# Weights in timed pieces, query loads ahead of the moves, routing in two parts, and unused matmuls in the first substitution

## The diff under test

- Weights: the three 3 MB weight matrices were issued whole from ScalarE's queue at the start. They now go over the sync queue in pieces (six halves of 128 rows, or four quarters), each waiting for the one two before it.
- Queries: the queries of group g+2 are loaded as soon as the first half of the outputs of g+1 is done, before the twenty moves of the output and not after them.
- The first half's ten moves of group 0 are split between the sync queue and ScalarE's.
- Start: the norms matmuls of group 1 (`diag_scores(1)`) come behind the outputs of group 0, and not behind its third substitution step; the key scores of group 1 and the state update of group 0 go into the first MLP's stream.
- Routing: `gate` takes over the weight and token steps from `assign`; the last group is routed in two parts, its first three tiles while the last tile is still computed. The row copies go from VectorE to ScalarE. The plan's running sum has three steps in place of seven, and the pads are scattered after its third step.
- Experts: each row's weight and token number come with the row tile, and not by a transfer of their own.
- Fillers: behind each of the seven substitution steps of group 0 stand two matmuls of 256 columns whose result nobody reads.

```diff
+FILLERS = 2
+PARTS = [(g, 0, B) for g in range(NG - 1)] + [(NG - 1, 0, B - 1), (NG - 1, B - 1, B)]
+GATE = 12
-PLAN = 7 + NE
+PLAN = 11
...
     if g == 0:
+        mlp(3.9)
+        for s in range(4):
+            out.append(("k", 1, s))
+            if s % 2:
+                mlp(2.6)
+        out.append(("state", 0, 0))
...
+    if g == NG - 1:
+        last = PIECES - NF1
+        out.extend(("mlp", g, i) for i in range(n, last + 2))
+        out.append(("gate", g, 0))
+        out.extend(("mlp", g, i) for i in range(last + 2, last + 7))
+        out.append(("rank", g, 0))
+        n = last + 7
...
+            def load_halves(dst, src, loaded):
+
+                for i in range(2 * KD):
+                    k, f = i // 2, slice(i % 2 * F1 // 2, (i % 2 + 1) * F1 // 2)
+                    if i >= 2:
+                        wait(loaded[i % 2], 16 * (i // 2))
+                    sp.dma_start(dst[:, k, f], src[k * P:(k + 1) * P, f]).then_inc(loaded[i % 2], 16)
...
             load_qt(0)
+            sp.dma_start(wroute[:, :, :], w_route.rearrange("(k p) n -> p k n", p=P)).then_inc(route_loaded, 16)
+            load_halves(woutT, w_out_t, woutT_loaded)
             load_rows(v_sb[0], v_rows, 0, v_loaded[0])
...
-            load_rows(k_sb, k_rows, 0, k_loaded)
-            load_rows(v_sb[1], v_rows, 1, v_loaded[1])
             wait(q_mm, 4)
             load_kt(1)
+            load_halves(win, w_in, win_loaded)
             load_qt(1)
-            move_y(0, 0)
-            move_y(0, 1)
+            load_rows(k_sb, k_rows, 0, k_loaded)
+            move_y(sp, 0, 0, XT_PARTS[:FIRST_MOVES])
+            move_y(sp, 0, 1, XT_PARTS)
+            for i in range(4):
+                f = slice(i * NF1 // 4, (i + 1) * NF1 // 4)
+                if i >= 2:
+                    wait(wout_loaded[i % 2], 16 * (i // 2))
+                sp.dma_start(wout[:, f, 0:DM], w_out.rearrange("(f p) n -> p f n", p=P)[:, f, :]).then_inc(wout_loaded[i % 2], 16)
+            load_rows(v_sb[1], v_rows, 1, v_loaded[1])
...
-                move_y(g + 1, 0)
-                move_y(g + 1, 1)
                 if g + 2 < NG:
+                    wait(out_mm, 2 * (g + 1) + 1)
                     load_qt(g + 2)
+                for half in range(2):
+                    move_y(sp, g + 1, half, XT_PARTS)
...
-            pool.wait_ge(plan_step, PLAN)
+            scatter_rows(NG)
+
+            pool.wait_ge(plan_step, 3)
             for e in range(NE):
                 pool.indirect_dma_start(slots[:, :], bass.IndirectOffsetOnAxis(pad_i[:, e:e + 1].bitcast(U32), 0),
                                         padrows[:, :], None).then_inc(pads_scattered[min(e, 1)], 16)
...
             for s in range(STAGES):
                 solve(0, s)
-                if s == 2:
-                    diag_scores(1)
+                pe.wait_ge(beta_ready, 1)
+                for n in range(FILLERS):
+                    pe.matmul(hp[:, 0, 0:2 * P], ones[:, :], mask2[:, :, :].rearrange("p a t -> p (a t)"), start=True, stop=True)
             outputs(0)
-            for s in range(4):
-                k_scores(1, s)
-            new_state(0)
-            pe.wait_ge(weights_ready, 1)
-            pe.wait_ge(win_loaded, 16)
-            pe.wait_ge(wout_loaded, 16)
+            diag_scores(1)
+            for i in range(2):
+                pe.wait_ge(win_loaded[i], 16 * KD)
```

More of the change, by code:

```diff
@@ L53 @@
 GATED = 7
-GATE = GATED + B + 8
+PARTS = [(g, 0, B) for g in range(NG - 1)] + [(NG - 1, 0, B - 1), (NG - 1, B - 1, B)]
+GATE = 12
+ASSIGN = [hi - lo + 3 for _, lo, hi in PARTS]
+ROUTED = [sum(GATE + n for n in ASSIGN[:i]) for i in range(len(PARTS) + 1)]
 NORM = 9
-PLAN = 7 + NE
+PLAN = 11
 XT_PARTS = [(h, lo, hi) for h in range(H) for lo, hi in
@@ L60 @@
 XT_DMAS = 16 * len(XT_PARTS)
+FIRST_MOVES = 5
 KT_DMAS = 16 * (1 + 4 * NB)
@@ L164, in build @@
         h2 = tiles[:, 0:NF2 * P].rearrange("p (m t) -> p m t", m=NF2)
-        xrow = tiles[:, 1024:1024 + DM]
+        xrow = tiles[:, 1024:1024 + ROW]
         xt2 = tiles[:, 1536:1536 + DM].rearrange("p (k t) -> p k t", k=KD)
         y_sb = tiles[:, 2048:2048 + DM]
-        cid = sb("cid", [P, 2])
+        mark = sb("mark", [P, 2])
+        weight = sb("weight", [P, 1])
+        token = sb("token", [P, 1], I32)
         late_sizes = dict(ht=NF1 * PAIR_T, xt1=KD * B * P, rows=B * ROW)
@@ L274, in invert, with move_y, rank_bank @@
                 done += 2
+        def move_y(eng, g, half, parts):
+            eng.wait_ge(y_copied, 2 * g + half + 1)
+            eng.sem_inc(passed if g or half or parts[0] == XT_PARTS[0] else act_passed, 1)
+            for h, lo, hi in parts:
+                p0 = (h // PAIRS) * HI + lo - h * D
+                src = yt[p0:p0 + hi - lo, :, :].rearrange("p (b r) t -> p b r t", b=B)
+                dst = xt[g % 2][lo % P:lo % P + hi - lo, lo // P, :].rearrange("p (b t) -> p b t", b=B)
+                eng.dma_start(dst[:, 2 * half:2 * half + 2, :],
+                              src[:, 2 * half:2 * half + 2, h % PAIRS, :]).then_inc(xt_loaded[half], 16)
+        def rank_bank(i):
+            return x2p[:, 1, :] if i < NG - 1 else hp[:, 0, :]
         def experts_tiles(eng, e):
@@ L363, in _ @@
                     sp.wait_ge(pads_scattered[e], 16 if e == 0 else 16 * (NE - 1))
[L364 removed]
+                count, end = first_tiles if e == 0 else experts_tiles(sp, e)
                 with sp.Fori(0, count) as j:
                     i = j + begin
[L367 to L368 removed]
+                    sp.wait_ge(mark_copied, i + 1)
+                    sp.dma_start(xrow, slots[bass.ds(j * P + e * REGION, P), :]).then_inc(tile_loaded, 16)
                 begin = end
[L371 to L372 removed]
+            sp.wait_ge(mark_copied, begin + 1)
+            sp.dma_start(xrow, slots[(NE - 1) * REGION:(NE - 1) * REGION + P, :]).then_inc(tile_loaded, 16)
             sp.wait_ge(tile_loaded, begin * 16 + 16)
@@ L405, in scale_v, with scatter_rows @@
                 pool.tensor_tensor(vv, vv, nrm_rows[:, :].unsqueeze(2).broadcast_to([P, U, D]), ALU.mult).then_inc(v_scaled, 1)
-            def scatter_rows(g):
-                pool.wait_ge(gate_step, GATE * (g + 1))
+            def scatter_rows(i):
+                g, lo, hi = PARTS[i]
+                pool.wait_ge(gate_step, ROUTED[i + 1])
+                pool.wait_ge(x2_copied, B * g + hi)
                 pool.sem_inc(pool_passed, 1)
-                for s in range(B):
+                for s in range(lo, hi):
                     pool.indirect_dma_start(slots[:, :], bass.IndirectOffsetOnAxis(slot_i[:, s:s + 1].bitcast(U32), 0),
@@ L436, in _ @@
                                         padrows[:, :], None).then_inc(pads_scattered[min(e, 1)], 16)
+            pool.wait_ge(plan_step, PLAN)
+            first_tiles = experts_tiles(pool, 0)
+            pool.sem_inc(y_free, 1)
             begin = 0
@@ L476, in solve, with copy_y @@
                                  att[blk, 2 * half + 1, 0:RH * D]).then_inc(w_copied[1], 1)
[L478 to L484, removed]
+            def copy_y(g, half):
+                if g >= 1:
+                    act.wait_ge(xt_loaded[half], XT_DMAS * g)
+                act.wait_ge(out_mm, 2 * g + half + 1)
+                act.copy(yt[0:PW, half * RH:(half + 1) * RH, :].rearrange("p (b r) t -> p b (r t)", b=2),
+                         att[0:PW, 2 * half:2 * half + 2, :]).then_inc(y_copied, 1)
             def mlp(g, n):
@@ L493, in mlp, with exps @@
                     act.copy(ht[:, 2 * m:2 * m + 2, :].rearrange("p f t -> p (f t)"), hp[:, m % 2, :]).then_inc(h_copied, 1)
[L495 to L499, removed]
+                elif f in (2 * NF1 - 1, 3 * NF1 - 1):
+                    t = f // NF1 - 1
+                    s = 2 * pair + t
+                    if s == 0:
+                        act.wait_ge(rows_free, g + 1)
+                    act.wait_ge(lg_copied, B * g + s + 1)
+                    act.copy(rows[:, s, 0:DM], x2p[:, t, 0:DM]).then_inc(x2_copied, 1)
+            def exps(i):
+                g, lo, hi = PARTS[i]
+                act.wait_ge(gate_step, ROUTED[i] + 2)
+                act.activation(ex[:, lo:hi, :], dl[:, lo:hi, :], ACT.Exp).then_inc(exp1, 1)
+                act.wait_ge(gate_step, ROUTED[i] + GATED)
+                act.activation(gl[:, 1, lo:hi], gl[:, 0, lo:hi], ACT.Exp, scale=-1.0).then_inc(exp2, 1)
             act.wait_ge(consts, 1)
             act.activation(warm[:, :], ones[:, 0:1], ACT.Sqrt)
[L503 to L508, removed]
             roots(0)
@@ L527, in _ @@
                 solve(0, s)
+            copy_y(0, 0)
+            move_y(act, 0, 0, XT_PARTS[FIRST_MOVES:])
             roots(1)
-            copy_y(0)
-            for s in range(4):
-                copy_k(1, s)
+            copy_y(0, 1)
             for g in range(NG):
@@ L539, in _ @@
                     elif kind == "out":
-                        copy_y(gg)
+                        copy_y(gg, 0)
+                        copy_y(gg, 1)
```

(102 more changed lines are left out.)

67 lines of the change are left out of this document (21 added, 46 removed).

## The program it belongs to

```python
k_n = k / (np.linalg.norm(k, axis=-1, keepdims=True) + 1e-06)
for t in range(S):
    y[:, :, t] = einsum('bhd,bhde->bhe', q[:, :, t], state)
    v_old = einsum('bhde,bhd->bhe', state, k_n[:, :, t])
    state = state + beta[t] * einsum('bhd,bhe->bhde', k_n[:, :, t], v[t] - v_old)
h = x @ w_in; x = np.maximum(0.01 * h, h) @ w_out
logits = x @ w_gate; e_idx = np.argmax(logits, axis=1)
# gate_w: softmax weight of the chosen expert; eom: sigmoid(x @ w_output_gate)
for e in range(8):
    mask = e_idx == e
    out[mask] = gate_w[mask, None] * eom[mask, e, None] * (np.maximum(x[mask] @ w1[e], 0) @ w2[e])
```

## Baseline

| what | value |
|---|---|
| median of three runs | 1180.29 us (1179.96 to 1180.66) |
| the profiled execution | 1179.11 us, its span 1177.1 us |
| granted TensorE clock, mean | 0.942 |
| TensorE matmuls busy | 1086.3 us (92% of the span) |
| VectorE / ScalarE / GpSimd busy | 317.4 / 167.3 / 299.8 us |
| first MLP matmul starts | 97.33 us |
| last MLP matmul ends, first expert matmul starts | 832.0 us, 852.86 us |
| 32 score matmuls at full clock (one of four steps) | 1.99 us |
| MLP matmul of 256 columns, mean | 381 ns |

### One profiled run, no edit

The page is one execution under the profiler, slowest core; times in us unless marked ns, Lnnn a source line. Parts: engine busy times, 40 slices in busy tenths (PEclk is TensorE's granted clock), DMA queues, the critical chain, the costliest instruction groups (busy, mean ns, idle before and its releaser), DMA issues.

```text
span 1177.1 us, 23832 instructions
## 1 busy us (share of the span) xinstructions
PE 1086.3 (92%) x10349; PEld 851.6 (72%) x10349; DVE 317.4 (27%) x710; ACT 167.3 (14%) x302; POOL 299.8 (25%) x447
## 2 busy tenths in 40 slices
PE   5879999899799998999899999999398999999996
PEld 5868687587586876687686877767186778878874
DVE  4833151262232523152232511311201101111110
ACT  2412022020211120021211111101000000000000
POOL 0308401840570118210580100100312211111111
PEclk7659999898899998999999999999699999999998
DMA  9913010420500214020200019200234331011110
GB/s 238 260 30 82 0 30 21 89 55 3 107 2 1 56 26 85 1 56 3 55 1 1 29 28 380 75 1 1 80 140 147 137 139 38 28 34 40 33 34 17
DMA packets 65864, 75.90 MB, mean 64 GB/s; under 512 B 23807, under 2 KB 54241, under 8 KB 64976
## 3 DMA queue, kind: packets, MB, share of 16 engines
q1 hardware_dynamic: 54704, 41.47, 14.6%
q0 software_dynamic: 7808, 23.66, 5.6%
q10 hardware_dynamic: 3264, 9.46, 2.5%
HBM read 58.54 MB, written 11.83 MB: 60 GB/s over the span
## 4 chain that ended last, share of the span: by engine, by line
PE 76%; SPq 10%; DMA 8%; issue 3%; DVE 1%; POOL 1%; ACT 1%; POOLq 0%; DVEq 0%; ACTq 0%
PE hp L923 22%; PE x2p L939 20%; PE hp L1038 10%; PE x2p L1028 9%; SPq L316 5%; DMA cid<-slots 3%; PE att L881 3%; PE att L872 3%; SPq L301 2%; PE att L815 2%; DMA arena<-in_qt 2%; PE att L892 2%; SPq L289 2%; PE att L847 2%; DMA out<-arena,cid 1%
## 5 line engine op out<-in xcount | busy, mean ns | idle before, releaser
L939 PE MATMUL x2p<-wout,late 128*128 128x400 f32 x768 | 273.4, 510 | 0.0
L939 PEld LDWEIGHTS x2p<-wout,late 128*128 128x128 f32 x768 | 144.9, 193 | 104.5 <-issue 5.2
L1028 PEld LDWEIGHTS x2p<-arena 128*128 128x128 f32 x1344 | 156.0, 194 | 8.4 <-ACT arena L551 1.3
L1028 PE MATMUL x2p<-arena 128*128 128x128 f32 x1344 | 156.3, 277 | 0.9 <-ACT arena L551 0.9
L1038 PE MATMUL hp<-arena 128*128 128x384 f32 x448 | 149.5, 487 | 7.2 <-DVE arena L781 7.2
L923 PE MATMUL hp<-arena,win 128*128 128x256 f32 x576 | 130.8, 383 | 1.6 <-DMA arena<-arena 1.6
L923 PE MATMUL hp<-late,win 128*128 128x256 f32 x576 | 128.6, 381 | 0.0
L1038 PEld LDWEIGHTS hp<-arena 128*128 128x128 f32 x448 | 83.0, 190 | 60.0 <-DVE arena L781 8.1
L493 ACT COPY late<-hp 128x512 f32<-128x512 f32 x96 | 56.2, 585 | 468.5 <-PE hp L923 468.5
L923 PEld LDWEIGHTS hp<-arena,win 128*128 128x128 f32 x576 | 107.7, 190 | 17.5 <-issue 1.7
L923 PEld LDWEIGHTS hp<-late,win 128*128 128x128 f32 x576 | 108.5, 190 | 16.1
(11 more groups left out here) (126 smaller groups left out, 805.2 us busy)
## 6 DMA issues: line engine op xcount, KB each, us to landing
arena<-in_w SPq DMA_DIRECT2D x8, 1536.0 KB, 16.9
arena<-in_w POOLq DMA_DIRECT2D x8, 1536.0 KB, 8.9
arena<-slots SPq DMA_DIRECT2D x29, 192.0 KB, 2.3
arena<-in_qt SPq DMA_DIRECT2D x12, 384.0 KB, 6.4
late<-in_w_out_t ACTq DMA_DIRECT2D x1, 3072.0 KB, 21.5
win<-in_w_in ACTq DMA_DIRECT2D x1, 3072.0 KB, 30.5
wout<-in_w_out ACTq DMA_DIRECT2D x1, 3072.0 KB, 46.6
arena<-in_kt SPq DMA_DIRECT2D x7, 384.0 KB, 4.6
```

What stands on the lines that cost most here:

```text
L939: ins = pe.matmul(x2p[:, t, 0:DM + NL], ht[:, f, t * P:(t + 1) * P], wout[:, f, :], start=(f == 0), stop=(f == NF1 - 1))
L1028: ins = pe.matmul(x2p[:, m // 4, (m % 4) * P:(m % 4 + 1) * P], w1_sb[e % NW][:, k, m * P:(m + 1) * P], xt2[:, k, :], start=(k == 0), stop= ...
```

## Measured

Change in run time: -2.6%.

The changed kernel takes 1149.65 us (median of 4 runs, 1149.39 to 1150.14), the kernel before beside it 1180.12 us (1178.91 to 1180.66). The ratio is 0.9744, with a 95% interval of 0.9727 to 0.9761: 30.5 us faster. The profiled execution has a span of 1147.7 us where before had 1177.1 us, and a mean granted clock of 0.956 where before had 0.942.

A forecast was written before the change was run, and what follows sets the result against it. The prediction took TensorE, busy for 92% of the span, to bound the kernel. Queries 22, clock 4, handover 9 and start 5 us summed to 40 us gained, so 1140 us, between 1125 and 1154.

The forecast's parts named there:

- Queries: TensorE's four waits for the transposed queries, 22.2 us in all, go because the load is issued ahead of the output moves.
- 4 us of clock: Gain of about 4 us for the TensorE clock that pauses such as the query waits cost.
- Handover: From last matmul to experts, where TensorE waited 16.3 us for the first rows: 9 us gained.
- three scatters less: At the handover, one tile's scatter instead of four behind the last matmul: 3.8 us at 1.28 us each.
- pads, plan and registers: At the handover, filling pads earlier, a shorter plan and register loads made beforehand: some 4 us gained.
- less cold start: At the handover to the experts, a less cold start: about 1 us gained.
- Start: Kernel's start, with norms, first moves, key scores, state update and fillers: 5 us gained, between -3 and +14.
- the next group's norms: At the start, the next chunk's norms no longer split the substitution (59.2 to 67.5 us): 8 us gone.
- the key scores: At the start, key scores and state update leave the shadow of the moves: about 5.5 us against the gain.
- Unused matmuls: Fillers in the substitution's seven steps: 5 to 11 us, recovered if they raise the clock, else costing some 8 us.
- The strongest way to a slower kernel: Query waits return as waits for output moves or ScalarE's copies while fillers run cold: about 1190 us; slower given 0.04.

## Review

### Why the prediction was right in its main term and wrong in what surrounds it

The time forecast was 1140 us (1125 to 1154) and 1149.65 us came out. The main cause of the gain is the early query load. Put back alone in the changed kernel, the late load takes everything away: 1182.44 us, ratio 1.0007. The early load alone in the kernel before brings 27.0 us: 1154.85 us, ratio 0.9755.

- **Queries, forecast 22 us of waits and 4 us of clock, 26 in all.** The waits were right: none is left of 22.2 us. The total was right as well, 27.0 us with this edit alone and 29.7 us when it was taken back from the changed kernel, but in part by luck, as two errors met. The clock was sized too low. After each pause of 5 to 6 us TensorE worked for a while at half clock: in the kernel before, the score step behind it (3.8 us for 2.06) and the MLP piece behind that lost 10.7 us over the four. And a new wait of 2.6 to 2.8 us, for GpSimd's inverse of group 2, came up behind them; with its own slow restart it cost 5.6 us where the query load alone was moved. 22.2 and 10.7 less 5.6 are 27.3.
- **Handover, forecast 9 us.** It gave 7.1 us: 20.83 to 13.75 us from the last MLP matmul to the first of an expert. The last scatter of rows starts 4.7 us after the last MLP matmul's end and not 10.5, 5.8 us earlier, and three scatters less at 1.28 us each are the 3.8 of it that were forecast. All the rest (the shorter chain before that scatter, pads, plan and registers) gave 3.3 us, where 4 and 1 for a less cold start were put. The pads still begin only behind the last scatter of rows (1.4 us, before 1.3), and the less cold start did not come: the first tile's matmuls took 7.64 us, before 7.22, and the granted clock was at 0.50 in both traces when they began.
- **Start, forecast 5 us gained.** This is the step that failed, in two places. First, the sum put 8 us for the next group's norms, which no longer split the substitution, as gone. They only moved behind the outputs, where they hold TensorE for 7.2 us before the first MLP matmul. That matmul does start 9.15 us earlier, but mostly because the key scores (4.1 us at full clock) and the state update (1.6 us) moved behind it into the MLP's stream, about as forecast; as the clock was at 0.61 from 88 to 92 us as well, 1.6 us are left at the product of keys and state of group 1, the next point at which both kernels do the same work. Second, and larger, the sum ended there. It asked what the earlier start releases on TensorE and not what the new order on the sync queue holds up. The value rows of group 1 now landed at 113.8 us, behind moves and weights; GpSimd, which scales them before it inverts, started at 113.9 us, in the kernel before at 87.5. TensorE stood for 11.8 us before the substitution of group 1 and worked at half clock after it. With this load ahead of the moves the kernel took 1137.41 us, ratio 0.9622 for 0.9744: the misplaced load costs 12 us by the spans and 14 us by the ratios. From the state product of group 1 to that of group 2 it took 108.3 us with the load late and 94.7 with it early. So the start as a whole was a loss of 12 us (13.6 less the 1.6 gained), and not a gain of 5. With the load in its place it is worth 0.4 us: the state product of group 2 starts at 238.65 us, and at 239.08 us in the kernel before with the early queries alone.
- **Unused matmuls, forecast to decide the start, at 5 to 11 us.** A pair was priced at 0.77 us at full clock and 1.5 at half; it took 1.1 and 2.0 (three pairs at 2.0 us, one at 1.3, three at 1.1), so that the 10.4 us in all lie at the upper end, although the clock rose halfway. That they might raise the clock was right: it went to 1.00 at about 67 us, and without them stayed at 0.50 until the outputs. Cost and gain cancel. Without them the changed kernel took 1148.25 us (ratio 0.9715 for 0.9744, intervals overlapping), and with the value rows early 1136.65 for 1137.41 us. They decide nothing.
- **Expert loop, forecast to give nothing.** It gave 7.5 us. In the profile of the kernel before, four waits of TensorE for VectorE (7.2 us, for line 781) could be read, and I passed over them. The transfer of 8 bytes a row, each row's weight and token number, stood behind 3 MB of weights in one queue. The change sends these numbers with the row tile; in the kernel before, issuing only those weights from ScalarE's queue, and thereby some 5 us earlier, took it to 1173.55 us, ratio 0.9942, and removed these waits as well.
- **The strongest way to a slower kernel** was that the query waits would return as waits for the output moves or ScalarE's copies. They did not; the wait that came up was for GpSimd's inverse, which I had not named.

Measured, the terms are 27.0 + 7.1 - 12 + 7.5 = 29.6 us, beside 30.5 for the whole change. So the sum of 40 us was as near the mark as it was by luck: of two errors in the terms, the missed loss at the start (17 us) and the missed gain in the expert loop (7.5 us), the second made up for part of the first. The last group's two-part routing, the weights in timed pieces and the new place of the norms were not run by themselves; the 7.1 us of the handover are read from the traces.

### What to carry to other kernels

When loads are put in a new order on an in-order queue, list for every load that moves back who needs it and when, on the engines off the critical path too: here one such load cost 12 us, more than the whole reordered start was forecast to win, and its cure was one line. And work that moves is not work that is gone: ask what stands behind its new place. A pause of the bounding engine is worth more than its length, where the work behind it runs at the low clock: here 22 us of waits were worth 27 to 30. And keep small transfers that someone waits for out of the queue that carries megabytes, or send their data along with a transfer that is waited for anyway.

### What the runs showed of the hardware that was not expected

Raising TensorE's clock can cost what it gives. In the first substitution two 256-column matmuls per step, whose result nobody reads, brought the granted clock from 0.50 to 1.00 at the fourth of seven steps. A step of small matmuls (64 records) fell from 2.77 to 1.55 us and the outputs behind them from 6.00 to 3.70 us, but the pairs took 10.4 us of TensorE's own time, and with the value rows early the first MLP matmul started at 89.1 us with them and at 88.2 us without.

A pause of 2 us in the middle of 256 tiny matmuls, put down to "issue", can cost the clock or not, in kernels that differ by nothing there. The changed kernel, at the norms matmuls of a later group and the matmuls behind them:

```profile
547.54 0.46 PE L873 MATMUL hp<-arena 48*32 48x32 f32 x34 [1.95 <-issue]
547.93 5.41 PE L960 MATMUL att<-arena 112*112 112x128 f32 x32
```

and the same place in the changed kernel without the unused matmuls:

```profile
543.27 0.27 PE L873 MATMUL hp<-arena 48*32 48x32 f32 x8 [2.02 <-issue]
543.46 3.75 PE L960 MATMUL att<-arena 112*112 112x128 f32 x32
```

The pauses are 1.95 and 2.02 us. Behind the first the granted clock was 0.64 from 549 to 553 us, behind the second it stayed at 1.00, and the same 32 records took 5.41 and 3.75 us.

The second profile is of a run of 1143.2 us, whose three sisters took 1148.2 to 1148.5 us; the kernel before with only the query load early had one run of 1145.7 beside 1154.8, 1154.9 and 1158.7 us. In both the short run had the highest mean granted clock, 0.957 beside 0.954 to 0.955 and 0.957 beside 0.945 to 0.948. Whether the longer ones had the low clock at these places was not seen, as only one execution of each kernel was profiled. But steps of 5 us between executions of one kernel are the size of what such a change is asked about, and three or four runs do not average them out.
